# Another order for the work of a layer-one pair

**Profiler page.** How to read it: one execution, slowest core, us unless ns; L and a number is a source line. 1 busy time by engine, 2 the same in 40 slices (tenths; PEclk the granted TensorE clock), 3 DMA queues, 4 the chain that set the end, 5 groups by cost and what they waited for, 6 DMA issues and landing times.

```text
span 1106.6 us, 14762 instructions
## 1 busy us (share of the span) xinstructions
PE 1045.9 (95%) x4982; PEld 506.1 (46%) x4982; DVE 927.3 (84%) x1295; ACT 799.0 (72%) x1101; POOL 241.4 (22%) x179
## 2 busy tenths in 40 slices
PE   9968988998998999998989999999999999999998
PEld 8843333443443444344434444444444444444565
DVE  6969888888888888888999998888888788787775
ACT  6767768788788788788879766667656756656655
POOL 0188854603612621630340110000000000000000
PEclk9999999999999999999999999999999999999999
DMA  9810401311211201001212201012011011111012
GB/s 359 293 23 0 96 1 38 59 37 39 39 57 39 34 1 38 1 1 53 81 46 86 74 1 39 20 20 74 18 20 24 35 20 20 34 20 20 1 20 53
DMA packets 112699, 53.51 MB, mean 48 GB/s; under 512 B 85616, under 2 KB 100592, under 8 KB 112624
## 3 DMA queue, kind: packets, MB, share of 16 engines
q1 hardware_dynamic: 112480, 52.32, 16.8%
q10 hardware_dynamic: 144, 0.26, 0.1%
HBM read 40.24 MB, written 12.32 MB: 47 GB/s over the span
## 4 chain that ended last, share of the span: by engine, by line
PE 47%; DVE 21%; issue 12%; ACT 10%; POOL 4%; DVEq 0%; ACTq 0%; POOLq 0%
PE ps L1713 10%; PE ps L1715 10%; PE ps L1714 9%; DVE h_sb L1070 5%; DVE g_lo L1087 5%; PE ps L1757 4%; PE ps L1756 4%; PE ps L1755 4%; DVE h_sb L1081 4%; ACT q_sb L746 2%; ACT q_sb L752 2%; ACT g_hi L689 2%; ACT s L689 1%; DVE h_sb L1078 1%; PE ps L1735 1%
## 5 line engine op out<-in xcount | busy, mean ns | idle before, releaser
L689 ACT ACTIVATE s<-ps 128x512 f32<-128x512 f32 (+1 forms) x360 | 200.3, 582 | 38.5 <-PE ps L1715 37.4
L1713 PE MATMUL ps<-xc_hi,wc_hi 128*128 128x512 f16 (+1 forms) x504 | 189.0, 375 | 3.2 <-ACT s L689 1.6
L1715 PE MATMUL ps<-xc_hi,wc_lo 128*128 128x512 f16 (+1 forms) x504 | 188.8, 375 | 0.0
L1714 PE MATMUL ps<-xc_lo,wc_hi 128*128 128x512 f16 (+1 forms) x504 | 188.8, 375 | 0.0
L1733 PE MATMUL ps<-g_hi,wo_hi 128*128 128x512 f16 (+1 forms) x384 | 144.6, 377 | 10.4 <-DVE g_lo L1087 10.3
L689 ACT ACTIVATE h_hi<-cg 128x512 f16<-128x512 f32 (+1 forms) x144 | 88.8, 621 | 86.1 <-DVE cg L1193 75.2
L1087 DVE SCALAR_TENSOR_TENSOR g_lo<-h_sb,sc,g_hi 128x1024 f16<-128x1024 f32 (+1 forms) x96 | 134.7, 1403 | 16.7 <-ACT g_hi L689 15.7
L1735 PE MATMUL ps<-g_hi,wo_lo 128*128 128x512 f16 (+1 forms) x384 | 144.6, 377 | 0.0
L1734 PE MATMUL ps<-g_lo,wo_hi 128*128 128x512 f16 (+1 forms) x384 | 144.4, 376 | 0.0
L689 ACT ACTIVATE g_hi<-h_sb,sc 128x1024 f16<-128x1024 f32 (+1 forms) x96 | 108.1, 1127 | 33.8 <-DVE h_sb L1081 21.8
L746 ACT ACTIVATE q_sb<-h_sb,sc 128x1024 f32<-128x1024 f32 (+1 forms) x96 | 88.5, 921 | 51.3 <-DVE h_sb L1070 32.1
(11 more groups left out here) (203 smaller groups left out, 1890.5 us busy)
## 6 DMA issues: line engine op xcount, KB each, us to landing
y_scratch<-y_sb SPq DMA_DIRECT2D x10, 512.0 KB, 3.0
xraw<-y_scratch SPq DMA_DIRECT2D x10, 512.0 KB, 4.3
out_dram<-outT_sb SPq DMA_DIRECT2D x80, 64.0 KB, 1.9
vstage<-in_v_dram SPq DMA_DIRECT2D x64, 64.0 KB, 2.4
qk_sb<-in_q_dram SPq DMA_DIRECT2D x7, 512.0 KB, 12.6
qk_sb<-in_k_dram SPq DMA_DIRECT2D x7, 512.0 KB, 13.8
wo_raw<-in_moe_w_out_dram SPq DMA_DIRECT2D x7, 512.0 KB, 9.7
w_in_raw<-in_moe_w_in_dram SPq DMA_DIRECT2D x4, 512.0 KB, 9.8
```

The costliest lines, as they stand in the source:

```text
L689: return nc.scalar.activation(dst, src, ACT.Copy, **kw)
L1713: nc.tensor.matmul(dst, w_h, x_h, start=p in ("p1", "p2", "p7"), stop=False, skip_group_check=True)
L1714: nc.tensor.matmul(dst, w_h, x_l, start=False, stop=False, skip_group_check=True)
L1715: nc.tensor.matmul(dst, w_l, x_h, start=False, stop=True, skip_group_check=True).then_inc(made[p], 1)
```

**Old kernel.**

| what | value |
|---|---|
| median of 3 runs (lowest, highest) | 1109.4 us (1108.69, 1110.55) |
| the profiled execution's own time, and its span | 1108.45 us, 1106.6 us |
| PE busy | 1045.9 us, 95% |
| DVE busy | 927.3 us, 84% |
| ACT busy | 799.0 us, 72% |
| POOL busy | 241.4 us, 22% |
| spare copies on ACT (`s<-ps`), x360 | 200.3 us, mean 582 ns |
| low half of g on DVE (`g_lo`), x96 | 134.7 us, mean 1403 ns |

**Reference program.**

```python
# q, k, v: (1, 6016, 256); w_in (256, 2048), w_out (2048, 256)
# w_gate, w_val: (256, 1536), w_out2 (1536, 256)
a = softmax(kn.T @ qn / tau)          # 256 x 256, norms over the tokens
x = v @ a
h = x @ w_in                          # layer one
g = where(h >= 1, h, where(h <= -1, 0, (h + 1) ** 2 / 4))
y = g @ w_out
xn = y / sqrt(mean(y * y) + 1e-6) * rms_g
out = (silu(xn @ w_gate) * (xn @ w_val)) @ w_out2      # layer two
```

**Change tried.** The spare copy of s1 moves on ScalarE ahead of the square of the pair before, and the first `combine` on VectorE ahead of the `maximum` of the pair before. The pieces run two places later, so that two of a pair's eight are done in the next pair, and stand elsewhere among the products. The peak matmuls move from p6 to p4, ahead of the pieces, and the product p2 that follows waits only for the reading of the peak (`peaks_read`), not for the scale. The high halves of x for stages 2 to 5, and of the layer-one weights 5 to 7, go from GpSimd to ScalarE, and the extras on ScalarE and VectorE stand at other points of a pair.

```diff
-PIECES1 = {"p6": 1, "p4": 3, "p5": 2, "p3": 2}
-PIECES0 = {"p6": 1, "p4": 1, "p5": 2}
+PIECES1 = {"p7": 1, "p6": 1, "p4": 2, "p5": 4}
+LATE_PIECES = 2
+PIECES0 = [{"p7": 1, "p6": 1, "p4": 2, "p5": 2}, {"p6": 1, "p4": 1, "p5": 2}]
...
# GpSimd
+            wo1_high()
             w1_high(2)
             w1_high(3)
-            wo1_high()
...
-            w1_high(5)
             split_wo1(2)
-            w1_high(6)
+            split_wo1(3)
...
-            split_wo1(3)
-            w1_high(7)
...
             for T in range(1, WT - 1):
                 xc_sums(T + 1)
                 y_squares(2 * T - 2)
                 y_squares(2 * T - 1)
-                for p in ("p1", "p2"):
-                    xc_high(T + 1, p)
                 scale_s(T + 1)
-                for p in ORDER[2:]:
-                    xc_high(T + 1, p)
...
# ScalarE, in a pair
+                ahead = 1 <= T < WT - 1
                 if n1:
                     relu(n1 - 1, 3)
+                spare(s1, "p1", c11_ready, n1, n, n1 % 2, s1_ready)
+                if n1:
                     square(n1 - 1, 1)
-                if p == 1 and T:
-                    copy_y(T - 1, 1)
-                spare(s1, "p1", c11_ready, n1, n, n1 % 2, s1_ready)
...
                 spare(s7, "p7", c22_ready, n1, n, 3, s7_ready)
                 spare(s2, "p6", c21_ready, n1, n, n1 % 2, s2_ready)
...
+                if ahead and p > 4:
+                    xc_high(T + 1, ("p2", "p6", "p5")[p - 5])
                 if n1:
                     g_high(n1 - 1, 1)
                 relu(n1, 0)
                 square(n1, 0)
...
+                if p == 1 and T:
+                    copy_y(T - 1, 1)
                 relu(n1, 2)
                 if p == 0 and T:
                     copy_y(T - 1, 0)
-                if 1 <= T <= SURVEYS and p == 1:
+                if n1 in (3, 4, 5):
+                    w1_high(n1 + 2)
+                if 1 <= T <= SURVEYS and p == 2:
                     wo2_squares(T - 1)
+                if ahead and p > 3:
+                    xc_high(T + 1, ("p1", "p7", "p4", "p3")[p - 4])
...
                 g_high(n1, 0)
# VectorE, in a pair
+                combine(h[:, 0, 0:n], s1, s1_ready, "p2", n1, n, 2, c11_ready)
                 if n1:
                     maximum(n1 - 1, 1)
-                combine(h[:, 0, 0:n], s1, s1_ready, "p2", n1, n, 2, c11_ready)
...
+                combine(h[:, 1, 0:n], s2, s2_ready, "p4", n1, n, 3, c21_ready)
... (the transposes and low halves of x now stand behind this one, one transpose a pair)
-                combine(h[:, 1, 0:n], s2, s2_ready, "p4", n1, n, 3, c21_ready)
                 if n1:
                     g_low(n1 - 1, 1)
...
# TensorE
+            def late_piece1(n1, i):
+                n1, i = divmod(8 * (n1 - 1) + i - LATE_PIECES, 8)
+                if n1 >= 0:
+                    piece1(n1, i)
...
                     if name == "p2" and p == (4 if T else 5) and T < WT - 1:
-                        pe.wait_ge(x_scale_ready, T + 2)
+                        pe.wait_ge(peaks_read, T + 1)
...
-                    if n1:
-                        for i in range(done, done + PIECES1.get(name, 0)):
-                            piece1(n1 - 1, i)
-                        done += PIECES1.get(name, 0)
-                    if T < WT - 1 and p == (3 if T else 4) and name == "p6":
+                    if T < WT - 1 and p == (3 if T else 4) and name == "p4":
                         pe.wait_ge(v_peak_ready, 2 * T + 2)
                         pe.wait_ge(c11_ready, n1 + 1)
                         spread_peak(PEAK_V + 2 * T + 2, ps[:, 2, 0:P])
                         spread_peak(PEAK_V + 2 * T + 3, ps[:, 2, P:2 * P]).then_inc(v_spread, 1)
+                    for i in range(done, done + PIECES1.get(name, 0)):
+                        late_piece1(n1, i)
+                    done += PIECES1.get(name, 0)
```

More of the change, by code:

```diff
@@ L295, in build @@
         last_spread = sem("last_spread")
-        last_read = sem("last_read")
+        peaks_read = sem("peaks_read")
         x_scale_ready = sem("x_scale_ready")
@@ L707, in w1_high @@
                     act.wait_ge(w1sum_ready, w1_sums_until(p))
+                if part is None:
+                    act.wait_ge(w1_hi_ready, p + 1)
                 act.wait_ge(w_scale_ready, 1)
@@ L724, in xc_high @@
                 if X:
-                    act.wait_ge(made[p], groups_before(X - 1 if X == WT else X))
-                if X == 0:
-                    act.wait_ge(x_scale_ready, 1)
+                    act.wait_ge(made[p], groups_before(X - 1 if X <= WT else X))
+                if X < WT:
+                    act.wait_ge(x_scale_ready, X + 1)
                 copy(xc_pair(X, p)[0][:, 0:n], xraw[:, slot, 0:n],
-                     scale=column(X_SCALE, X) if X == 0 else 1.0).then_inc(xc_hi_ready, 1)
+                     scale=column(X_SCALE, X) if X < WT else 1.0).then_inc(xc_hi_ready, 1)
             def relu(n1, qt):
@@ L1272, in exponents, with read_peak @@
                 step(nc.vector.tensor_scalar(bits(unit), bits(most), EVEN_EXPONENT, None, ALU.bitwise_and))
+            def read_peak(X):
+                dve.wait_ge(v_spread, X + 1)
+                nc.vector.tensor_reduce(column(V_MAX, X), ps[:, 2, 0:2 * P], axis=AX_X,
+                                        op=ALU.max).then_inc(peaks_read, 1)
             def scale_x(X):
-                dve.wait_ge(v_spread, X + 1)
-                step(nc.vector.tensor_reduce(column(V_MAX, X), ps[:, 2, 0:2 * P], axis=AX_X, op=ALU.max))
+                dve.wait_ge(peaks_read, X)
                 exponents(V_MAX + X, UNIT + X, ROOT + X, 1.0 / SHIFT)
@@ L1342, in read_last @@
                 nc.vector.tensor_reduce(last_max, ps[:, 2, 0:2 * P].rearrange("p (i c) -> p i c", c=P), axis=AX_X,
-                                        op=ALU.max).then_inc(last_read, 1)
+                                        op=ALU.max).then_inc(peaks_read, 1)
             def scale_last():
-                dve.wait_ge(last_read, 1)
+                dve.wait_ge(peaks_read, WT)
                 nc.vector.tensor_scalar(O2_SUM, O2_SUM, LEAST, 2.0 ** -25, ALU.max, ALU.mult)
@@ L1418, in _ @@
                         v_peak(1, 0)
+                    if p == 4:
+                        read_peak(1)
                     if p == 7:
@@ L1423, in _ @@
                 if sums:
-                    if p < 2:
-                        transpose_v(T + 1, 2 * p)
+                    if p == 3:
+                        read_peak(T + 1)
+                    if p < 4:
+                        transpose_v(T + 1, p)
                     if p in (4, 5):
@@ L1428, in _ @@
                     if p == 6:
-                        xc_low(T + 1, "p2")
+                        xc_low(T + 1, "p7")
                     if p == 7:
                         xc_low(T + 1, "p4")
-                combine(h[:, 1, 0:n], s2, s2_ready, "p4", n1, n, 3, c21_ready)
                 if n1:
@@ L1443, in _ @@
                         w1_low(p + 1)
-                    if p == 7:
-                        xc_low(1, "p4")
                 if sums:
-                    if p < 2:
-                        transpose_v(T + 1, 2 * p + 1)
                     if p in (4, 5):
                         sum_channels(2 * T + p - 6)
[L1451 to L1454, removed]
                 if T == WT - 2 and p == 1:
@@ L1476, in _ @@
                 if T == 0:
-                    if p == 0:
-                        wo1_low(0)
-                        w1_low(2)
                     if p == 1:
@@ L1492, in _ @@
                     if p == 7:
+                        xc_low(1, "p4")
                         xc_low(1, "p5")
@@ L1504, in _ @@
                         xc_low(T + 1, "p1")
+                        xc_low(T + 1, "p2")
                     if p == 6:
@@ L1507, in _ @@
                     if p == 7:
+                        xc_low(T + 1, "p5")
                         xc_low(T + 1, "p3")
@@ L1529, in _ @@
                 g_low(n1, 0)
+                if n1 == 0:
+                    wo1_low(0)
+                    w1_low(2)
                 if last:
@@ L1862, in _ @@
                     if name == "p2" and p == (4 if T else 5) and T < WT - 1:
-                        pe.wait_ge(x_scale_ready, T + 2)
+                        pe.wait_ge(peaks_read, T + 1)
                     if name == "p2" and p == 6 and T == WT - 2:
-                        pe.wait_ge(last_read, 1)
+                        pe.wait_ge(peaks_read, WT)
                     if name == "p2" and T == WT - 2 and p == 2:
@@ L1879, in _ @@
                         make_w1(7)
-                    if n1:
-                        for i in range(done, done + PIECES1.get(name, 0)):
-                            piece1(n1 - 1, i)
-                        done += PIECES1.get(name, 0)
-                    if T == WT - 2 and p == 1 and name == "p6":
-                        sum_groups(0, n1)
```

(13 more changed lines are left out.)

**Predicted.** The prediction took PE's matmuls (9.65 us a pair) as the floor, with the dependency ring just over it at 9.8. Savings of 22 us in wide stages and 2 to 3 in stages one and six gave 1085 us, between 1073 and 1101.

**Effect.** The edit saved 1.8% of the run time.

| | median | lowest to highest |
|---|---|---|
| kernel before | 1109.45 us (4 runs) | 1108.69 to 1110.55 |
| changed kernel | 1089.41 us (4 runs) | 1088.97 to 1089.79 |

The ratio is 0.9818, with a 95% interval of 0.9801 to 0.9836: 20 us less, or 1.8%.

What follows compares the result with a forecast made beforehand.

Steps and rivals of the forecast that it cites:

- the chain of dependent work on ScalarE and VectorE: In a layer-one pair, the dependency ring of the new order, g_hi through relu, copy, square and maximum, gives about 9.8 us.
- PE's floor: In a layer-one pair, 45 matmuls of 512 columns, one started every 0.215 us, cost PE 9.65 us.
- For the four wide stages 10.8 falls to about 10.1: Layer one's four wide stages: us per pair, saving 0.7 in each of 32 pairs, 22 us.
- Stages one and six, with their own extras, 2 to 3 us together: Layer one's stages one and six, which have their own extras, were to save 2 to 3 us together.
- VectorE was to gain by GpSimd's copies going away: VectorE's g_lo took 1.28 us with GpSimd idle, 1.62 beside it; dropping GpSimd's copies was to gain some tenths a pair.
- The peak matmuls were to stop waiting for the scale: On PE, the peak matmuls were to stop waiting for the scale's small operations; no size of its own.
- The x copies fit into the gap in which ScalarE waits for the maximum: On ScalarE, seven added x copies a stage, about 0.6 us each, were to fit, nearly, into its wait for the maximum.
- The way to the other side: 28 x and three weight copies on ScalarE (about 20 us) and a p4 stall land on PE: 1119 us; slower, chance 0.11.
- The later pieces were to give the copies and g_lo about 1.3 us more slack each: Two pieces moved between the first three products and p6 were to give copies and g_lo halves about 1.3 us more slack each.

**Why the prediction was right in its total and wrong in its parts.**

The main cause of the measured gain is the order of the pair: ScalarE copies s1 ahead of the square of the pair before, and VectorE makes the first sum ahead of the maximum. With that alone put back the kernel took 1111.2 us in place of 1089.4, no faster than the kernel before (1109.3 in the same series), and PE's wait for the copies rose from 5.7 to 28.1 us. The two swaps were not tried apart; the copy is what PE's wait names. A second, smaller cause is in the first pair: the two moves there, made alone in the old kernel, gave 1103.9 us. A third, by the traces, is the move of three weight copies from GpSimd to ScalarE, which took a 3.2 us wait of PE out of the sixth pair. Against these works a wait that the change makes itself: with the transposes of v back at their old pairs the changed kernel takes 1076.7 us, so their new places cost 12.7 us.

- The forecast was 1085 us, in a range of 1073 to 1101. The median is 1089.4. That it came so near is in part luck: the wide stages gave 13 us less than forecast, and the first and last together 9 us more.
- The forecast walked the chain of dependent work on ScalarE and VectorE and put it at 9.8 us a pair, just over PE's floor of 9.65 (45 matmuls of 0.215 us, which is 9.68). The mechanism is right, in that a quiet pair came down to PE's own time. The sizes are off a little: PE's starts are 9.71 us apart, so the floor is 0.06 us higher, and VectorE made its quiet pairs in 9.58 to 9.61 us while it caught up, so the chain is at least 0.2 us shorter than 9.8. A quiet pair gained about 0.5 us.
- "For the four wide stages 10.8 falls to about 10.1": this step failed. They fell to 10.5 (83.6 to 85.1 us for eight pairs), 9 us in all in place of 22. I left GpSimd out of the walk. Its program is in order too: the sums of the next stage's x stand ahead of the squares of y. The transposes of v that feed the sums were spread from two pairs over four, so the sums started in the fourth pair, the squares 8.6 us behind that, and VectorE waited 2.9 us for them with g_lo behind it. The trace has it four times, 10.7 us in all. With the transposes back, the wide stages took 80.0 to 83.1 us, 10.0 to 10.4 a pair and 10.1 in the mean, which is what I had forecast for them.
- The moved second copy of y was given no cost of its own. PE waits 6.4 us for it, in five places, and never waited for it before. With order and pieces both put back the wait is 8.9 us, so it isn't theirs. No run put the copy back alone.
- "Stages one and six, with their own extras, 2 to 3 us together": this step failed the other way. Stage one gave 12.5 us and stage six lost 1.2. PE's wait of 7.5 us for the first g_lo was in the trace before, and the diff moves both things that made it (a GpSimd copy of w_out behind two weight copies, and VectorE's wait of 8 us for it ahead of g_lo). I read neither. In the run with only these two moves the first pair fell from 21.3 to 14.7 us. Another 3 us of stage one is its sixth pair (13.95 to 10.97 us), where the trace before has PE waiting 3.2 us behind GpSimd's last weight copy, which the change gave to ScalarE; with the pair's order and the pieces put back it still takes 10.80. The loss of stage six is its second pair (9.23 to 12.66 us): the second copy of y, moved back on ScalarE, holds up the queue of transfers, and VectorE waits 2.7 us for weights that are loaded behind it. With order and pieces back it takes 12.33 us, so it isn't the pair's order. Both are read from traces; neither move was tried alone.
- VectorE was to gain by GpSimd's copies going away. It doesn't matter: with the copies back on GpSimd the time is 1089.15 us. I had taken one long g_lo beside GpSimd (1.62 us) for the effect of these copies; in the mean of one stage they cost it 30 ns, 1,311 against 1,281.
- The peak matmuls were to stop waiting for the scale. Their move was not put back alone, so its part isn't shown; PE's 4.6 us ahead of them are gone.
- The x copies fit into the gap in which ScalarE waits for the maximum: right, ScalarE is busy for 9.35 of 9.58 us and PE doesn't wait. The way to the other side (all 20 us of copies land on PE, 1119 us) didn't occur.
- The later pieces were to give the copies and g_lo about 1.3 us more slack each. For g_lo that is their part: with them alone put back the kernel takes 1098.6 us, and PE's wait for g_lo rises from 12.1 to 18.8 us. For the copies it isn't shown: PE's wait for them was 1.7 us with the pieces back and 5.7 without.

**What to carry to other kernels.**

When the order of a pipeline is redone, walk every engine's program to its end, the lightly loaded ones too: GpSimd was busy for 17% of the span, and an input handed to it two pairs later cost 12.7 us through what stood behind it in order. Look for the largest single wait before you look at the rhythm, and see whether the diff touches what made it. An instruction that the bounding engine waits for goes ahead of one that nobody needs soon: here a 0.6 us copy ahead of 1.15 us of square, with the matching swap on VectorE, was worth 21.8 us over 48 pairs. And measure a rhythm on the engine that bounds it: VectorE's starts gave 9.6 us for pairs that took PE 9.71.

**What the runs showed that I had not expected.**

GpSimd being busy doesn't tell how much VectorE slows down. With the x copies back on GpSimd, two g_lo of the same shape ran wholly beside copies of the same shape and took 1.28 and 1.74 us:

```profile
206.81 1.28 DVE L1091 SCALAR_TENSOR_TENSOR g_lo<-h_sb,sc,g_hi 128x1024 f16<-128x1024 f32 x1
211.60 1.74 DVE L1091 SCALAR_TENSOR_TENSOR g_lo<-h_sb,sc,g_hi 128x1024 f16<-128x1024 f32 x1
```

In the changed kernel the maximum with two inputs from SBUF, 1.28 us in a quiet pair, took 2.22 us at one place beside GpSimd's squares and additions:

```profile
203.46 2.22 DVE L1085 SCALAR_TENSOR_TENSOR h_sb<-q_sb,sc,h_sb 128x1024 f32<-128x1024 f32 x1
```

The Trainium skill, page "SBUF — State Buffer", section "SBUF: two separate sides", says that the port pair shared by the two engines is an exclusive lock, which a VectorE instruction with two SBUF inputs takes against a GpSimd instruction that reads SBUF, and that the loser waits for the whole instruction. The trace agrees with it in kind: 0.94 us more beside a GpSimd addition of 1.27 us. The seven x copies a stage read SBUF too. Put back on GpSimd in the changed kernel they took 2.16 us each in the mean of stage 2, where the shortest high half (`xc_hi`) of the run took 1.56, added 30 ns to the mean g_lo, and nothing to the time: here it was mostly GpSimd that got longer, which nobody waited for.
